# moe2 of a three-stage kernel: the centred solu is turned by VectorE in 32x32 blocks and through DRAM instead of by TensorE

### What does this kernel compute?

```python
h = x @ w_in                                   # 4608 x 1024
e = np.exp(h - np.max(h, axis=-1, keepdims=True))
sm = e / (np.sum(e, axis=-1, keepdims=True) + 1e-09)
solu = h * sm
mu = np.mean(solu, axis=-1, keepdims=True)
var = np.mean((solu - mu) ** 2, axis=-1, keepdims=True)
ln = (solu - mu) / np.sqrt(var + 1e-06) * g_ln
return ln @ w_out                              # 4608 x 512
```

### Which lines change?

For pairs 1 to 16 the 16 transposes of TensorE are replaced. ScalarE now centres (`centre`, in place). VectorE transposes the centred tile in 32x32 blocks (`turn_blocks`, reading `solu` with a step of 32 elements and writing into `terms`), SP stores it in a new DRAM tensor of 512 KB for each i (`store_c`) and loads it back with another order of partitions (`load_c`, runs of 1 KB) into `c_raw`. `high` and `low` then read `c_raw` in SBUF instead of `ps_t`. In the result partition p of block ft holds feature 8p + ft, so w_out2 and gain are loaded in that order; gain by 128 runs of 32 bytes. Pairs 0 and 17 still go by TensorE, reading `solu` with a step of 8 elements and centred by VectorE.

Both outputs of a step are now those of pair u-2. Step 1 has the output of tile 0 alone, step 2 that of tile 1 alone, and in the last steps `output` of tile 0 of pair 16 comes after step 17. The order of work in `step` of ScalarE, VectorE, GpSimd and SP is rewritten. Magnitudes and coefficients wait for gain as well (48 for 32), and two semaphores are merged into others.

```diff
 def turn(pe, c, j, i, back):
+    columns = solu[i].rearrange("p (q f) -> p f q", f=FT2)
     for ft in range(FT2):
-        mm = pe.transpose(ps_t[:, ft, :], solu[i][:, ft * P:(ft + 1) * P], ident[:, :])
+        mm = pe.transpose(ps_t[:, ft, :], columns[:, ft, :], ident[:, :])
...
+def by_blocks(i):
+    return solu[i].rearrange("p (x n) -> p n x", n=PACK)
+def turn_blocks(dve, c, j, i, back):
+    dve.wait_ge(centred, k + 1)
+    dve.transpose(terms[i].rearrange("p (n x) -> p n x", n=PACK), by_blocks(i)).then_inc(blocks_turned, 1)
+def centre(act, c, j, i, back):
+    act.wait_ge(nmean_ready, k + 1)
+    act.activation(solu[i], solu[i], ACT.Identity, bias=nmean[t]).then_inc(centred, 1)
...
+def store_c(sp, u, i):
+    sp.wait_ge(blocks_turned, 2 * u - 1 + i)
+    wait_for(sp, c_in[i], 16 * (u - 1))
+    sp.dma_start(c_scratch[i].rearrange("t f a x -> (t f) (a x)"), terms[i]).then_inc(c_stored[i], 16)
+def load_c(sp, u, i):
+    sp.wait_ge(c_stored[i], 16 * u)
+    sp.wait_ge(c_lo_ready, 2 * u + i - 1)
+    sp.dma_start(c_raw[i].rearrange("p (t x) -> p t x", t=P // PACK),
+                 c_scratch[i].rearrange("t f a x -> (f a) t x")).then_inc(c_in[i], 16)
 for u in range(COUPLES):
+    if u >= 2:
+        for i in range(2): store_c(sp, u - 1, i)
+        for i in range(2): load_c(sp, u - 1, i)
     store(sp, 2 * u - 4)
-    store(sp, 2 * u - 3)
 ...
     if u + 2 < COUPLES:
         for i in range(2): load_y(sp, u // 2 + 1, u % 2 * 2 + i)
+    store(sp, 2 * u - 3)
...
 def high(act, c, j, i, back):
-    act.wait_ge(turned, k + 1)
     wait_for(act, o_done, k - 1)
+        act.wait_ge(c_in[i], 16 * (2 * c + j - back))
+        act.activation(by_tokens(c_hi[i]), c_arrived(i), ACT.Copy).then_inc(c_hi_ready, 1)
```

More of the change, by code:

```diff
@@ L1203, in solu_norm_block @@
     c_lo = [sb(f"c_lo{i}", [P, FT2, P], vec_at + 4096 * (3 + i), F32R)[:, :, :] for i in range(2)]
+    c_raw = [sb(f"c_raw{i}", [P, FF2], rational["x1_at"] + 4096 * i)[:, :] for i in range(2)]
     result = [sb(f"result{i}", [P, DM], vec_at + 20480 + 2048 * i)[:, :] for i in range(2)]
@@ L1259, in solu_norm_block @@
     turned = sem("turned")
+    blocks_turned = sem("blocks_turned")
+    c_stored = [sem(f"c_stored{i}") for i in range(2)]
+    c_in = [sem(f"c_in{i}") for i in range(2)]
     o_done = sem("o_done")
@@ L1500, in step @@
+            first, second = is_couple(c, j, 1), is_couple(c, j, 2)
+            if first:
                 turn(pe, c, j, 0, 1)
             wait_for(pe, c11_ready, u - 1)
[L1502 to L1512, removed]
@@ L1513, in step @@
-            if is_couple(c, j, 1):
+            pe.wait_ge(y_lo_ready, RING * c + t + 1)
+            product(pe, 1, bank_a, y_block(t, 0), w_block(0, 0), True)
+            wait_for(pe, c21_ready, u - 1)
+            pe.wait_ge(y_sum_lo_ready, u)
+            if first:
+                pe.wait_ge(w_diff_lo_ready, 2)
+            product(pe, 6, bank_b, y_sums(j, 2), w_diffs(2), True)
+            if first:
                 output(pe, c, j, 0, 1, front)
                 pe.wait_ge(solu_ready, 2)
-            else:
-                output(pe, c, j, 1, 2, every)
-                turn(pe, c, j, 0, 1)
+            elif second:
+                output(pe, c, j, 1, 2, front)
+            else:
+                output(pe, c, j, 0, 2, every)
@@ L1530, in step @@
[L1530 to L1542, removed]
@@ L1543, in step @@
-            if not is_couple(c, j, 1):
-                output(pe, c, j, 0, 1, rear)
+            product(pe, 5, bank_c, y_sums(j, 1), w_diffs(1), True)
+            pe.wait_ge(p1_out, u)
+            product(pe, 2, bank_a, y_block(t, 1), w_block(1, 0), False)
+            pe.wait_ge(u2_ready, u)
+            if first:
+                pe.wait_ge(w_diff_lo_ready, 3)
+            product(pe, 7, bank_b, y_sums(j, 3), w_diffs(3), False)
+            if first:
+                turn(pe, c, j, 1, 1)
+                output(pe, c, j, 0, 1, rear)
+            elif second:
+                output(pe, c, j, 1, 2, rear)
+            else:
+                output(pe, c, j, 1, 2, front)
@@ L1546, in tensor @@
+            pe.wait_ge(y_lo_ready, RING * c + t + 2)
+            pe.wait_ge(u3_ready, u)
+            if first:
+                pe.wait_ge(w_diff_lo_ready, 4)
+            product(pe, 4, bank_b, y_block(t + 1, 1), w_diffs(4), False)
+            pe.wait_ge(c22_ready, u)
+            product(pe, 3, bank_c, y_sums(j, 4), w_block(1, 1), False)
+            if not first and not second:
+                output(pe, c, j, 1, 2, rear)
         couples(step)(pe)
         c, j = COUPLES // 2 - 1, 1
+        output(pe, c, j, 0, 1, every)
@@ L1624, in step @@
                 return
[L1625 to L1640, removed]
+            if is_couple(c, j, 1):
+                first_product_out(act, c, j)
+                square(act, c, j, 1, 1)
+                root(act, c, j, 1)
                 for i in range(2):
                     split_y_hi(act, c + (j + 1) // 2, (j + 1) % 2, i)
-            emit(act, c, j, 1, 2)
-            if treated:
-                high(act, c, j, 0, 1)
@@ L1646, in step @@
[L1646 to L1655, removed]
+                top_left(act, c, j)
@@ new lines, in step @@
+            first_product_out(act, c, j)
+            centre(act, c, j, 0, 1)
+            if not is_couple(c, j, LAST - 1):
+                sums_high(act, c + (j + 1) // 2, (j + 1) % 2)
+            centre(act, c, j, 1, 1)
+            top_left(act, c, j)
+            for i in range(2):
+                split_y_hi(act, c + (j + 1) // 2, (j + 1) % 2, i)
+            square(act, c, j, 0, 1)
+            square(act, c, j, 1, 1)
+            emit(act, c, j, 0, 2)
+            root(act, c, j, 1)
+            high(act, c, j, 0, 1)
@@ L1700, in step @@
                                    y_sum_hi[j][:, :, :, :].bitcast(F32), ALU.subtract).then_inc(y_sum_lo_ready, 1)
+            if not early:
+                for i in range(2):
+                    split_y_lo(pool, c, j, i)
         couples(step)(pool)
@@ L1763, in low @@
             dve.wait_ge(c_hi_ready, k + 1)
-            dve.tensor_tensor(c_lo[i], ps_t[:, :, :], c_hi[i].bitcast(F32), ALU.subtract).then_inc(c_lo_ready, 1)
+            if on_tensor(c, j, back):
+                dve.tensor_tensor(c_lo[i], ps_t[:, :, :], c_hi[i].bitcast(F32), ALU.subtract).then_inc(c_lo_ready, 1)
+            else:
+                dve.tensor_tensor(by_tokens(c_lo[i]), c_arrived(i), by_tokens(c_hi[i]).bitcast(F32),
+                                  ALU.subtract).then_inc(c_lo_ready, 1)
         def w_differences(dve):
@@ L1795, in step @@
                 return
[L1796 to L1800, removed]
-            inverse(dve, c, j, 1)
[L1802 to L1806, removed]
-                dve.wait_ge(p1_out, u)
-                dve.tensor_tensor(top[:, COLS:], bank_b, first_product, ALU.add).then_inc(u2_ready, 1)
@@ L1809, in step @@
-            variance(dve, c, j, 1)
-            scaling(dve, c, j, 1)
+            if is_couple(c, j, 1):
+                inverse(dve, c, j, 1)
+                dve.wait_ge(w_diff_ready, 4)
+                u2(dve, c, j)
+                variance(dve, c, j, 1)
+                scaling(dve, c, j, 1)
+                u3_and_c22(dve, c, j)
+                low(dve, c, j, 1, 1)
+                c21(dve, c, j)
+                c12(dve, c, j)
+                return
+            largest(dve, c, j, 0, 1)
@@ L1859, in build @@
         rational = rational_block(nc, ctx, sbuf, kept, a, b, a2_d, wp_d, y_scratch, w1[2:], attention)
-        solu_norm = solu_norm_block(nc, ctx, sbuf, kept, w_in2, w_out2, gain, y_scratch, out, ident, rational)
+        solu_norm = solu_norm_block(nc, ctx, sbuf, kept, w_in2, w_out2, gain, y_scratch, c_scratch, out, ident, rational)
         block = ctx.enter_context(nc.Block())
```

176 lines of the change are left out of this document (123 added, 53 removed).

### What does the profiler show before the change?

The page is one execution under the profiler, slowest core; times in us unless marked ns, Lnnn a source line. Parts: engine busy times, 40 slices in busy tenths (PEclk is TensorE's granted clock), DMA queues, the critical chain, the costliest instruction groups (busy, mean ns, idle before and its releaser), DMA issues.

```text
span 1198.6 us, 23144 instructions
## 1 busy us (share of the span) xinstructions
PE 1150.4 (96%) x8736; PEld 1026.4 (86%) x8736; DVE 1052.7 (88%) x1686; ACT 836.2 (70%) x1334; POOL 438.4 (37%) x284
## 2 busy tenths in 40 slices
PE   6788889999999999999999999999999999999998
PEld 3454559999999999999999999987888888888887
DVE  6998989999999999999999999987776776777762
ACT  4576898888888888888888888744554554554533
POOL 2433333343333433334334333444444443443300
PEclk9899999999999999999999999999999999999999
DMA  9998963211112102121121201211211211211111
GB/s 343 373 389 306 343 254 101 83 38 56 56 49 83 56 29 83 49 73 51 44 83 48 73 29 56 77 70 36 60 47 35 61 44 41 56 44 52 44 27 36
DMA packets 72799, 116.13 MB, mean 97 GB/s; under 512 B 9728, under 2 KB 40448, under 8 KB 72704
## 3 DMA queue, kind: packets, MB, share of 16 engines
q1 hardware_dynamic: 72704, 114.85, 29.1%
HBM read 74.46 MB, written 40.37 MB: 96 GB/s over the span
## 4 chain that ended last, share of the span: by engine, by line
PE 85%; DVE 9%; issue 3%; ACT 2%; DMA 0%; SPq 0%; DVEq 0%; ACTq 0%
PE ps_y L73 11%; PE ps_y L75 11%; PE ps_y L74 11%; PE ps_h L73 6%; PE ps_h L75 6%; PE ps_h L74 6%; PE ps_o L73 5%; PE ps_o L75 5%; PE ps_o L74 5%; PE ps_h L1449 4%; PE ps_h L1450 4%; PE ps_h L1451 4%; PE ps_t L1474 2%; DVE kT L640 1%; PE ps_s L407 1%
## 5 line engine op out<-in xcount | busy, mean ns | idle before, releaser
L1073 POOL TENSOR_TENSOR den<-den,h_abs 128x576 f32<-128x576 f32 x128 | 223.4, 1745 | 388.9 <-ACT den L1026 388.8
L73 PE MATMUL ps_y<-g_hi,wout_hi 128*128 128x288 f32 x1024 | 303.2, 296 | 1.7 <-ACT wp_out L573 1.7
L74 PE MATMUL ps_y<-g_lo,wout_hi 128*128 128x288 f32 x1024 | 302.1, 295 | 0.0
L75 PE MATMUL ps_y<-g_hi,wout_lo 128*128 128x288 f32 x1024 | 301.1, 294 | 0.0
L73 PEld LDWEIGHTS ps_y<-g_hi,wout_hi 128*128 128x128 f32 x1024 | 191.8, 187 | 1.9 <-ACT wp_out L573 1.9
L75 PEld LDWEIGHTS ps_y<-g_hi,wout_lo 128*128 128x128 f32 x1024 | 192.9, 188 | 0.0
L74 PEld LDWEIGHTS ps_y<-g_lo,wout_hi 128*128 128x128 f32 x1024 | 192.1, 188 | 0.0
L73 PE MATMUL ps_h<-x_hi,wp_hi 128*128 128x288 f32 x512 | 152.2, 297 | 1.2 <-DVE wp_lo L1088 1.1
L74 PE MATMUL ps_h<-x_lo,wp_hi 128*128 128x288 f32 x512 | 151.0, 295 | 0.0
L75 PE MATMUL ps_h<-x_hi,wp_lo 128*128 128x288 f32 x512 | 150.5, 294 | 0.0
L1020 ACT ACTIVATE h_abs<-ps_h 128x576 f32<-128x576 f32 x128 | 83.3, 651 | 82.7 <-PE ps_h L75 82.6
(11 more groups left out here) (168 smaller groups left out, 2551.6 us busy)
## 6 DMA issues: line engine op xcount, KB each, us to landing
wp_scratch<-wp_out SPq DMA_DIRECT2D x32, 512.0 KB, 5.8
wp_lo<-wp_scratch SPq DMA_DIRECT2D x32, 512.0 KB, 4.1
k_main<-in_k SPq DMA_DIRECT2D x16, 576.0 KB, 7.1
q_main<-in_q SPq DMA_DIRECT2D x16, 576.0 KB, 6.6
v_main<-in_v SPq DMA_DIRECT2D x16, 576.0 KB, 6.5
y_scratch<-y_out SPq DMA_DIRECT2D x16, 576.0 KB, 3.4
y_lo<-y_scratch SPq DMA_DIRECT2D x36, 256.0 KB, 3.3
out<-result SPq DMA_DIRECT2D x144, 64.0 KB, 1.7
```

The lines of the kernel that those rows point to most:

```text
L73: pe.matmul(out, lh, rh, start=first, stop=False)
L74: pe.matmul(out, lh, rl, start=False, stop=False)
L75: return pe.matmul(out, ll, rh, start=False, stop=last)
L1073: pool.tensor_tensor(den[s % 3][:, :, :], den[s % 3][:, :, :], h_abs[:, :, :], ALU.mult)\
```

### How long did it take before?

| | |
|---|---|
| three runs | 1197.96, 1202.1 and 1202.68 us (median 1202.1) |
| the profiled execution | 1200.37 us, its span 1198.6 us |
| granted TensorE clock, mean | 0.991 |
| attention | about 0 to 180 us |
| moe | about 180 to 790 us |
| moe2 | about 790 to 1198.6 us |
| busy over the span | DVE 88%, ACT 70%, POOL 37% |

### What did the forecast say?

TensorE's own work was taken to bound moe2, the stage changed. Turns -28.5, start +4.0, end 0 and gain -0.3 sum to -24.8 us, a median of 1177.3; range 1172 to 1198, the forecast's own 1174 to 1182.

### Did it help?

Run time went down by 1.6%.

| | before | changed |
|---|---|---|
| median of runs side by side (4 each) | 1200.03 us | 1181.06 us |
| lowest to highest | 1197.74 to 1202.68 | 1179.73 to 1181.89 |
| span of the profiled execution | 1198.6 us | 1180.1 us |
| first turn of moe2 to its last matmul | 394.17 us | 374.55 us |

The ratio is 0.9837, 95% interval 0.9822 to 0.9852: 19.0 us less. The forecast was 24.8 less, a median of 1177.3. A "turn" is TensorE's transpose of one tile; the last line of the table is from the start of the first turn to the start of the last matmul.

A forecast was written before the change was run, and what follows sets the result against it.

The forecast's parts named there:

- rival B: Middle steps of moe2: loop through all engines outlasts the 20.4 us step, each us over costing 14 us; chance 0.28.
- signs of being right: In moe2: y every 20.4 us, no TensorE waits in steps 4 to 16, transposes of 1.2 us, among others.
- 32 turns x 0.89 = 28.5: TensorE in pairs 1 to 16: dropping both turns of each pair saves 28.5 us, 0.89 a turn.
- The block transposes, 1.20 us: VectorE's two added transposes a step, reading every 32nd element: 1.20 us each, at most 2.40.
- The loop, 19.6 us: Chain from one pair's tile 1 block transpose to the next's, through DRAM: 19.6 us, 0.8 under the step.
- Added traffic makes the DMAs late (C): Rival: store and load through DRAM take 5.8 us each, loop 24.0, kernel slower at 1228 us; chance 0.07.
- The start, 4.0: Steps 2 and 3 of moe2: TensorE waits cost 4.0 us, 1.2 and 2.7 by step; between 0 and 6.
- The end, 0, and 1 if the cover is gone: Last step of moe2: tile 0 of pair 16 is back from DRAM in time, costing 0, or 1 us without cover.
- Gain, 0.3 less: Gain loaded as 128 runs instead of 1024 single values saves 0.3 us, between 0 and 1.0.
- four turns with a step of 8, 0: The four turns left on TensorE, reading every 8th element, cost nothing extra; at most 3.6 us.
- VectorE's load: VectorE's work in a middle step of moe2: 16.9 us of 20.4, with transposes totalling 2.40.
- exposed: `low` reading c_raw in SBUF may contend with GpSimd's sums, lengthening the loop by up to 0.5 us.

The follow-up runs named there:

- e3: Changed kernel with block transposes reading runs of 32 neighbouring elements, w_out2 and gain laid out to fit, gain loaded later: 1175.34 us, ratio 0.9788.
- e10: Changed kernel without the stores and loads through DRAM, transposes writing straight into c_raw, row order wrong: 1175.08 us, ratio 0.9784.
- e11: Kernel before with one of eight TensorE transposes left in each turn of pairs 1 to 16, on another chip than e6: 1182.57 us, ratio 0.9839.
- e7: Changed kernel with block transposes reading every 2nd element in tile 0 and every 4th in tile 1, not every 32nd: 1173.72 us, one execution.
- e8: e3 with each store of c made twice, the second when the first has landed: 1211.46 us, ratio 1.0056.
- e2: Changed kernel with `high` of the last step's tile 0 placed earlier in ScalarE's order: 1179.75 us, ratio 0.9823.
- e1: The changed kernel run again without edits, against the kernel before: 1179.46 us, ratio 0.982.
- e6: Kernel before with one of eight TensorE transposes left in each turn of pairs 1 to 16: 1190.17 us, ratio 0.9897.

### Why was the prediction right, and where it was off?

The time fell as forecast, and 1181.1 us lies in the forecast's own range (1174 to 1182), at the near edge of what rival B was given (1181 to 1190 for half of its effect). The turns' price and the trip through DRAM came out as said, and the waits of the start nearly so. Three of the signs of being right did not: y is loaded every 20.65 us and not every 20.4, TensorE waits in steps 4 to 16, and the transposes take 2.12 us.

- **32 turns x 0.89 = 28.5.** Right. The step without turns is 20.40 in e3, 20.40 in e10, and e11 gives the same price.
- **The block transposes, 1.20 us.** The mis-sized term: 2.12. I gave the most weight to rows 11 and 12, a stepped read on TensorE, 14% dearer; besides the engine, those two rows differ in the partitions they use (32 and 128), so they never were a clean price of the step. On VectorE it costs 0.90 us more (1.22 in e3). The upper bound of 2.40 held it, and the Trainium skill's rule beside rival B ("SBUF — State Buffer", Door 1: The DMA port swizzle) pointed the right way.
- **The loop, 19.6 us.** Term by term from the chain above: store and load 7.3 (forecast 7.4); `high` and its hand-over 1.2 (1.15); `low` 1.1 (1.2); to the first `weighted` 2.5 (2.5); the two `weighted` 1.65 and 1.55 (1.4 and 1.9); up to u2 0.5 (1.0); u2 0.7 (0.6); two transposes 4.1 (2.4). Unrounded the chain is 20.5. The transposes add 1.7, the operations up to u2 give back 0.5 and the rest 0.2. So instead of a margin of 0.8 there was an excess of 0.1 in this step, and of 0.25 on average by the loads of y. By B's rule, one for one beyond 20.4, that average is 14 x 0.25 = 3.5 us; the 12 steps shown lost 3.0. As the average is itself a measured step, this is no test of the rule; e3, e7, e8 and e10 are.
- **Added traffic makes the DMAs late (C).** Store 2.8 and load 4.3 against 3.4 and 3.8: the sum is right by 0.1.
- **The start, 4.0.** Waits in steps 2 and 3, start to start less 0.227: 0.2, 0.9, 1.0, 0.7 and 0.5, together 3.4. They are those that were named: P4 for u3, an output for c_lo, P7 for u2; up to P7 of step 3, priced at 2.7, the waits of that step are 1.7 (the output's 1.0, which stands ahead of P7, and its own 0.7). What the sum missed is that the wait of 1.7 us for c_lo in step 2 before (the longer of the first line of rows 3) is gone with that output.
- **The end, 0, and 1 if the cover is gone.** It was 3.6. The output of tile 0 of pair 16 waited 2.0 us (start to start), and behind the wait seven matmuls took 0.427 each where 0.227 is usual, and two more part of that, 1.6 us in all. That is the lower of the clock's two levels (granted clock 0.66 on average from 1150 to 1155 us, in the window above):

```profile
1148.10 0.39 PE L75 MATMUL ps_o<-wout_hi,c_lo 128*128 128x512 f32 x1
1150.32 0.50 PE L73 MATMUL ps_o<-wout_hi,c_hi 128*128 128x512 f32 x1 [1.83 <-DVE c_lo L1853]
...
1151.28 0.63 PE L73 MATMUL ps_o<-wout_hi,c_hi 128*128 128x512 f32 x1
1151.70 0.63 PE L74 MATMUL ps_o<-wout_lo,c_hi 128*128 128x512 f32 x1
```

  I had `high` behind the exponentials of tile 34 and c_lo just in time; the order as written puts it behind those of tile 35, and e2 shows that this was the wait. I had no term for the clock.
- **Gain, 0.3 less; four turns with a step of 8, 0.** moe2 began at 800.91 us against 799.79, and at 799.60 in e1: the difference is smaller than chance, so gain's saving is not shown. The last turns, with the stepped read, take 0.78 us from first to last start, where the kernel before has 0.76, though their weight loads take 192 ns in place of 140: 0 was right.

Together: against -28.5 stand +3.4 at the start, -1.7 of the old wait, +3.0 in the middle, +3.6 at the end: -20.2, measured -19.6 in moe2. The remaining 0.6 us is unexplained. The direction was right because the price of being wrong about the loop was small: the excess over a step counts, not the whole of the error. Twice 0.92 us of error became 0.25 a step. Part of that is luck. With 2.12 for each transpose and all else as forecast, the loop would have been 21.4, 1.0 over, 14 us: some 1191. That the other terms came out 0.8 shorter was not foreseen.

VectorE's load was foreseen at 16.9 us a step. With transposes of 1.22 it is 14.7 (72.16% of 20.4 in e3), 2.2 less, mostly in small operations that now run while GpSimd is idle: L1820 in the changed kernel, L1734 before, takes 0.16 us and not 0.70, and L1757 of the kernel before takes 1.28, its counterpart 0.16. That GpSimd's rest is the cause was not tested. That slack bought nothing; the loop bound, not the engine.

What the prediction read as `weighted` "alone" (1.22 us from 975.83) was not quite that: GpSimd's first sum starts at 976.45. And `low`, which was called exposed when it reads c_raw in SBUF, takes 1.21 to 1.23 us in the kernel before, the changed one, e3 and e8. In one step of e3 it runs from 961.50 beside GpSimd's first sum and still takes 1.23, while that sum takes 1.61 us where the next takes 0.74 (GpSimd's durations are rough). So the 0.5 us that the prediction allowed for it did not show.

### What carries over to other kernels?

When work is moved off the bounding engine through other engines and DRAM, add up the loop from one use to the next and compare it with the step: margin costs nothing (e3, e7, e10), excess costs about one for one in each step (e8: 1.6 over in the loop shown, 1.9 a step on average). Price an operation by a row with the same engine and the same access pattern; where there is none, ask whether the layout can be chosen so that the read is in runs, as here, where only the weight rows had to be laid out in another order and 4.1 us were gained (e3 against e1, on one chip). And look at the last step apart: an order of work whose waits are covered in the loop may have no cover there.

### What was not expected of the hardware?

- A VectorE transpose of 128x1024 float32 in 32x32 blocks takes 1.20 to 1.25 us for elements 4 or 8 bytes apart and 1.94 to 2.28 us for 16 to 128 bytes.
- TensorE's clock was at its lower level behind waits of 2.0 us (changed kernel), 2.5 (e6), 4.2 and 5.9 (e8), for about eight matmuls each, and stayed at the upper one behind waits of 1.5 us (e1), 1.7 (kernel before), 2.2 (e8, step 5) and 2.5 (e11, the same wait as in e6). Such a fall cost 1.6 us, and what decides between them stays open.
- The first of eight transposes on TensorE costs 0.23 us of the step, each further one 0.10 (step of 22.19 us with eight, 20.85 with one, 20.40 with none).
